# Token blocks of 256 instead of 288, and a first attention pass of 256 queries, in an attention and feed-forward kernel

## What was changed

Blocks are 256 tokens (9 of them). The first pass takes queries 0 to 255 in two tiles, the second the other 320 in three tiles of 128 rows, the last of which overlaps the one before by 64 rows. The weights of layer one arrive in a buffer that holds all sixteen chunks and whose space the low parts take over; eight semaphores count the loads. Ahead of block one, the output of the first passes goes from on-chip memory straight into the block's input. Block one waits for each chunk's split at the unit that uses it. All tiles are normalized with `tensor_tensor` on GpSimd. The first turn of the loop over batches is written out, and one more block of layer one follows the loop. `W1_FIRST` is 16, so that no chunk is left for the later split steps.

```diff
-BLK = S // 2
+BLK = 256
-PASS_TILES = [(0, 1, 2), (3, 4)]
-PASS_Q = [(0, 3 * P), (3 * P, S)]
+BASE = [min(P * i, S - P) for i in range(QT)]
+KEYS = [base + P for base in BASE]
+PASS_TILES = [(0, 1), (2, 3, 4)]
+PASS_Q = [(0, 2 * P), (2 * P, S)]
-STAGE1 = 4
+W1_SEMS = 8
+W1_FIRST = 16
 GROUPS = [
-    [[(0, 0, (0, 1, 2))],
-     [(1, 0, (1, 2)), (2, 256, (2,))]],
-    [[(0, 0, (3, 4)), (1, 192, (3, 4))],
-     [(2, 0, (3, 4)), (3, 192, (3, 4)), (4, 384, (4,))]],
+    [[(0, 0, 0), (1, P, 2 * P)]],
+    [[(0, 2 * P, 0), (3, 3 * P, S - 2 * P)],
+     [(4, 4 * P, P // 2), (1, 2 * P, P)],
+     [(2, 2 * P, 0)]],
 ]
...
-W1_SPLIT, W1_EVERY, W1_LAG, W1_AHEAD = -1.45, 0.65, 0.75, 1.0
-X_FIRST = (7.0, 7.85, 7.95)
-FIRST, SLOT = (4.8, 0.8), (2.6, 3.0)
+W1_SPLIT, W1_EVERY, W1_LAG, W1_AHEAD = -1.45, 0.55, 0.75, 1.5
+W1_LATER, W1_LATER_EVERY = 0.5, 1.5
+X_FIRST = ((7.0, 7.2), (9.0, 9.2))
+FIRST, SLOT = (4.4, 0.8), (2.75, 3.0)
...
         w_hi = sb("w_hi", [P, FC, 2 * DM], F32R)
+        with ExitStack() as early:
+            w_raw = sb("w_raw", [P, FC, 2 * DM], scope=early)
         w_lo = sb("w_lo", [P, FC, 2 * DM], F32R)
...
-                if isinstance(b, int) and b < 0 and h // 2 >= X_PARTS[-1][0]:
-
-                    sp.dma_start(x_raw[rows, h // 2, :], x_head[:, j % 2, 0:BLK]).then_inc(s_x_in[-1], 16)
-                    q0 = BLK
-                dst = x_dram[bass.ds(b + (j >= H), 1), rows, h // 2, q0:q1].rearrange("a p s -> (a p) s")
-                sp.dma_start(dst, x_head[:, j % 2, q0 - first:q1 - first]).then_inc(s_xst[h], 16)
+                if isinstance(b, int) and b < 0:
+
+                    dst = x_raw[rows, h // 2, :]
+                else:
+                    dst = x_dram[rows, h // 2, bass.ds(S * b + (S * (j >= H) + q0), q1 - q0)]
+                sp.dma_start(dst, x_head[:, j % 2, 0:q1 - q0]).then_inc(s_xst[h], 16)
...
             def load_w1(c):
-                if c >= STAGE1:
-                    w_low_wait(sp, c - STAGE1)
-                sp.dma_start(w_stage1[:, c % STAGE1, :], w1[c, :, :]).then_inc(s_wst1[c % STAGE1], 16)
+                if c >= W1_SEMS:
+                    sp.wait_ge(s_whi, c - W1_SEMS + 1)
+                sp.dma_start(w_raw[:, c, :], w1[c, :, :]).then_inc(s_w1[c % W1_SEMS], 16)
...
-                    if fresh:
-                        w_low_wait(pe, FC + fc)
+                    if fresh is not None:
+                        w_low_wait(pe, fresh + fc)
...
-            w_low_wait(pe, FC - 2)
-            w_low_wait(pe, FC - 1)
...
-            with pe.Fori(0, B - 1) as b:
+            turn_of_loop(0, 2, split=True)
+            with pe.Fori(1, B - 1) as b:
                 turn_of_loop(b, 2)
             turn_of_loop(B - 1, 1)
-            for T in (NBLK, NBLK + 1):
+            for T in (NBLK - 1, NBLK, NBLK + 1):
...
-                        t = prob[0:ROWS[i], buf, OFF[i]:OFF[i] + KEYS[i]]
-                        r = rden[0:ROWS[i], buf, i:i + 1]
-                        if i == PASS_TILES[p][0]:
-                            last = nc.gpsimd.tensor_tensor(t, t, r.to_broadcast([ROWS[i], KEYS[i]]), ALU.mult)
-                        else:
-                            last = nc.gpsimd.tensor_scalar(t, t, r, None, ALU.mult)
+                        t = prob[:, buf, OFF[i]:OFF[i] + KEYS[i]]
+                        last = nc.gpsimd.tensor_tensor(t, t, rden[:, buf, i:i + 1].to_broadcast([P, KEYS[i]]), ALU.mult)
```

More of the change, by code:

```diff
@@ L39 @@
 QT = 5
-ROWS = [min(P, S - P * i) for i in range(QT)]
-KEYS = [min(P * (i + 1), S) for i in range(QT)]
-PASS_TILES = [(0, 1, 2), (3, 4)]
-PASS_Q = [(0, 3 * P), (3 * P, S)]
+KT = (S + P - 1) // P
+BASE = [min(P * i, S - P) for i in range(QT)]
+KEYS = [base + P for base in BASE]
+PASS_TILES = [(0, 1), (2, 3, 4)]
+PASS_Q = [(0, 2 * P), (2 * P, S)]
 QW = [q1 - q0 for q0, q1 in PASS_Q]
 KW = [q1 for _, q1 in PASS_Q]
-QK_FIRST, QK_COLS = [0, QW[0]], QW[0] + KW[0]
+KTS = [(kw + P - 1) // P for kw in KW]
+QK_FIRST, QK_COLS = [0, QW[0]], [QW[0] + KW[0], KW[1] + QW[1]]
 Q_AT, K_AT = [0, KW[1]], [QW[0], 0]
-OFF = [0, P, 3 * P, 0, KEYS[3]]
-PCOLS = KEYS[3] + QT * P
+OFF = [0, P, 0, KEYS[2], KEYS[2] + KEYS[3]]
+PAD = OFF[4] + KEYS[4]
+PCOLS = OFF[4] + KT * P
 SCALE = D ** -0.5
@@ L61 @@
 RING = 4
-WIDE = KEYS[3]
+WIDE = BASE[-1]
 GROUPS = [
-    [[(0, 0, (0, 1, 2))],
-     [(1, 0, (1, 2)), (2, 256, (2,))]],
-    [[(0, 0, (3, 4)), (1, 192, (3, 4))],
-     [(2, 0, (3, 4)), (3, 192, (3, 4)), (4, 384, (4,))]],
-]
-GCOLS = [[sum(ROWS[i] for _, _, members in group for i in members) for group in groups] for groups in GROUPS]
+    [[(0, 0, 0), (1, P, 2 * P)]],
+    [[(0, 2 * P, 0), (3, 3 * P, S - 2 * P)],
+     [(4, 4 * P, P // 2), (1, 2 * P, P)],
+     [(2, 2 * P, 0)]],
+]
+GSPAN = [[(min(at for _, _, at in group), max(at + KW[p] - q0 for _, q0, at in group)) for group in groups]
+         for p, groups in enumerate(GROUPS)]
 PIECES = [
@@ L112, in tiles_before, with groups_before, group_buffer @@
     return len(PASS_TILES[1]) * min(j, H) + len(PASS_TILES[0]) * max(j - H, 0)
[L115 to L121, removed]
+def groups_before(j):
+    if j < 0:
+        return len(GROUPS[0]) * j
+    return len(GROUPS[1]) * min(j, H) + len(GROUPS[0]) * max(j - H, 0)
+TURN_TILES, TILES_BEFORE_0 = QT * H, len(PASS_TILES[0]) * H
+TURN_GROUPS, GROUPS_BEFORE_0 = sum(map(len, GROUPS)) * H, len(GROUPS[0]) * H
+def group_buffer(j, g):
+    return (GROUPS_BEFORE_0 + groups_before(j) + g) % 2
 WHEN = {
@@ L133 @@
     "q_low": ([-2.1], [-2.0]),
[L134 to L142, removed]
+    "score": ([-1.75, -1.7], [-1.6, -1.55, -1.15]),
+    "reduce": ([-1.5, -1.35], [-1.35, -1.15, -0.85]),
+    "exp": ([-1.3, -1.1], [-1.15, -0.95, -0.65]),
+    "rden": ([-0.7], [-0.5]),
+    "norm": ([-0.6], [-0.4]),
+    "turn": ([0.0], [0.0, 0.05, 0.45]),
+    "evacuate": ([0.2], [0.15, 0.25, 0.65]),
+    "pt_low": ([0.35], [0.25, 0.35, 0.75]),
+    "value": ([0.6], [0.5, 0.6, 1.0]),
     "v_high": ([-0.4], [-0.4]),
     "v_low": ([-0.2], [-0.2]),
-    "fetch": ([0.9], [1.0]),
-    "join": ([1.05], [1.15]),
-    "store_x": ([1.2], [1.3]),
+    "fetch": ([0.9], [1.15]),
+    "join": ([1.05], [1.25]),
+    "store_x": ([1.2], [1.35]),
 }
 LOADS = ("load_qk", "load_v", "load_cum")
-W1_SPLIT, W1_EVERY, W1_LAG, W1_AHEAD = -1.45, 0.65, 0.75, 1.0
-X_FIRST = (7.0, 7.85, 7.95)
-FIRST, SLOT = (4.8, 0.8), (2.6, 3.0)
+W1_SPLIT, W1_EVERY, W1_LAG, W1_AHEAD = -1.45, 0.55, 0.75, 1.5
+W1_LATER, W1_LATER_EVERY = 0.5, 1.5
+X_FIRST = ((7.0, 7.2), (9.0, 9.2))
+FIRST, SLOT = (4.4, 0.8), (2.75, 3.0)
 ACTIVATE, G_HIGH, G_LOW, SUM = 1.1, 1.6, 2.2, 0.9
@@ L180, in first_batch_steps @@
         time = W1_SPLIT + c * W1_EVERY
-        steps += [(time - W1_AHEAD, ("load_w1", c))] if c > 0 else []
-        steps += [(time, ("w_high", c)), (time + W1_LAG, ("w_low", c))]
-    steps += [(X_FIRST[0], ("load_x", 2, 0)), (X_FIRST[1], ("x_high", 2, 0)), (X_FIRST[2], ("x_low", 2, 0))]
+        steps += [(min(time - W1_AHEAD, H - 0.5), ("load_w1", c))] if c > 0 else []
+        steps += [(time, ("w_high", c)), (time + W1_LAG, ("w_low", c))] if c < W1_FIRST else []
+    for part, (high, low) in enumerate(X_FIRST):
+        steps += [(high, ("x_high", 0, part)), (low, ("x_low", 0, part))]
     return in_order(steps)
@@ L211, in refill_steps, with turn_steps @@
     return steps + [(None, FC + HALF - 1)] if T == NBLK else steps
-def turn_steps(blocks):
+def turn_steps(blocks, split=False):
     per_block, steps = len(block_steps()), []
@@ L235, in turn_steps @@
         steps.append((per_block + Y_STORE, ("store_y", 0, 0)))
+    for c in range(W1_FIRST, FC) if split else ():
+        time = W1_LATER + (c - W1_FIRST) * W1_LATER_EVERY
+        steps += [(time, ("w_high", c)), (time + W1_LAG, ("w_low", c))]
     return in_order([(time, step) for time, step in steps if step[0] not in LOADS or step[1] > 1])
 def attention_feed_forward(nc, qk, v, f, w1, w2, alpha, out):
-    x_dram = nc.dram_tensor("x_scratch", (B, P, KC, S), F32, kind="Internal").ap()
+    x_dram = nc.dram_tensor("x_scratch", (P, KC, B * S), F32, kind="Internal").ap()
     y_dram = nc.dram_tensor("y_scratch", (NBLK, P, KC, BLK), F32, kind="Internal").ap()
@@ L320, in attention_feed_forward @@
         s_xst = [sem(f"x_head_stored{h}") for h in range(H)]
-        s_wst1 = [sem(f"w1_staged{j}") for j in range(STAGE1)]
+        s_w1 = [sem(f"w1_in{j}") for j in range(W1_SEMS)]
         s_wst2 = [sem(f"w2_staged{j}") for j in range(STAGE2)]
@@ L347, in tiles, with groups @@
             return TURN_TILES * b + (TILES_BEFORE_0 + tiles_before(j))
+        def groups(b, j):
+            return TURN_GROUPS * b + (GROUPS_BEFORE_0 + groups_before(j))
         def into(b, j, per_load):
@@ L393, in store_x, with load_x1 @@
                 sp.wait_ge(s_join, number(b, j) + 1)
-                h, (first, q1) = j % H, PASS_Q[pass_of(j)]
-                q0 = first
+                h, (q0, q1) = j % H, PASS_Q[pass_of(j)]
                 rows = slice(D * (h % 2), D * (h % 2) + D)
```

(153 more changed lines are left out.)

72 lines of the change are left out of this document (32 added, 40 removed).

## What the kernel has to compute

```python
cum = np.cumsum(np.log(np.clip(f, 0.0001, 1.0)), axis=-1)
scores = scale * (q @ k.T) + cum[..., :, None] - cum[..., None, :]   # -1e9 above the diagonal
attn = softmax(scores) @ v                       # (4, 8, 576, 64)
x = attn.transpose(0, 2, 1, 3).reshape(2304, 512)
h = x @ w_in                                     # 512 -> 2048
x = (np.maximum(h, 0) + alpha * np.minimum(h, 0)) @ w_out
h = x @ w2_in
g = np.where(h >= 1, h, np.where(h <= -1, 0.0, (h + 1) ** 2 / 4))
return g @ w2_out
```

## Baseline

| what | value |
|---|---|
| median time | 1075.8 us |
| the profiled execution | 1078.35 us, its span 1076.5 us |
| TensorE matmul busy | 1021.1 us (95%), 7521 instructions |
| weight loads on TensorE | 1002.6 us (93%) |
| VectorE / ScalarE / GpSimd busy | 645.0 / 504.3 / 581.9 us |
| granted TensorE clock, mean | 0.998 of full speed |
| chain that ended last | TensorE 84%, GpSimd 6%, issue 4% |
| DMA | 75.45 MB, mean 70 GB/s, 204 and 210 GB/s in the first two fortieths |

### Its profile

The page is one execution under the profiler, slowest core; times in us unless marked ns, Lnnn a source line. Parts: engine busy times, 40 slices in busy tenths (PEclk is TensorE's granted clock), DMA queues, the critical chain, the costliest instruction groups (busy, mean ns, idle before and its releaser), DMA issues.

```text
span 1076.5 us, 23216 instructions
## 1 busy us (share of the span) xinstructions
PE 1021.1 (95%) x7521; PEld 1002.6 (93%) x7521; DVE 645.0 (60%) x1661; ACT 504.3 (47%) x1220; POOL 581.9 (54%) x597
## 2 busy tenths in 40 slices
PE   3759999999999999999999998999999999999998
PEld 2649999989999989999999998999999999999998
DVE  6857757746676576677477447555554454454554
ACT  6855657545566355575465225333333323232322
POOL 4977767647866576776578347432323323232322
PEclk9999999999999999999999999999999999999999
DMA  7742243322342232332222514010101010101000
GB/s 204 210 144 73 63 112 92 83 65 69 77 118 72 66 91 61 92 100 74 88 70 57 208 60 142 1 45 1 44 0 44 0 44 0 44 0 44 0 22 22
DMA packets 38751, 75.45 MB, mean 70 GB/s; under 512 B 5824, under 2 KB 23168, under 8 KB 38656
## 3 DMA queue, kind: packets, MB, share of 16 engines
q1 hardware_dynamic: 38656, 74.27, 23.9%
HBM read 59.95 MB, written 14.16 MB: 69 GB/s over the span
## 4 chain that ended last, share of the span: by engine, by line
PE 84%; POOL 6%; issue 4%; DVE 3%; ACT 2%; DMA 0%; SPq 0%; ACTq 0%; DVEq 0%; POOLq 0%
PE ps_u L573 37%; PE ps_u L559 33%; PE ps_t L524 5%; PE ps_o L540 4%; PE ps_s L511 3%; POOL prob L894 2%; PE ps_s L513 2%; POOL g_lo L909 1%; ACT prob L637 1%; POOL w_lo L920 1%; POOL k_ex L879 1%; POOL prob L892 0%; DVE g_tmp L778 0%; DMA w_stage<-w 0%; DVE g_tmp L793 0%
## 5 line engine op out<-in xcount | busy, mean ns | idle before, releaser
L909 POOL TENSOR_TENSOR g_lo<-g_tmp,g_hi 128x288 fp32r<-128x288 f32 x256 | 209.8, 826 | 334.9 <-ACT g_hi L661 334.9
L559 PE MATMUL ps_u<-x_hi,w_hi 128*128 128x288 f32 x1024 | 307.9, 301 | 12.3 <-POOL w_lo L920 5.8
L573 PE MATMUL ps_u<-g_hi,w_hi 128*128 128x288 f32 x1024 | 307.6, 300 | 2.3 <-POOL g_lo L909 2.3
L573 PE MATMUL ps_u<-g_hi,w_lo 128*128 128x288 f32 x1024 | 303.6, 296 | 0.0
L559 PE MATMUL ps_u<-x_lo,w_hi 128*128 128x288 f32 x1024 | 302.8, 296 | 0.0
L559 PE MATMUL ps_u<-x_hi,w_lo 128*128 128x288 f32 x1024 | 302.4, 295 | 0.0
L573 PE MATMUL ps_u<-g_lo,w_hi 128*128 128x288 f32 x1024 | 299.9, 293 | 0.0
L559 PEld LDWEIGHTS ps_u<-x_hi,w_hi 128*128 128x128 f32 x1024 | 193.3, 189 | 14.7 <-issue 9.7
L573 PEld LDWEIGHTS ps_u<-g_hi,w_hi 128*128 128x128 f32 x1024 | 193.4, 189 | 3.3 <-POOL g_lo L909 2.5
L573 PEld LDWEIGHTS ps_u<-g_lo,w_hi 128*128 128x128 f32 x1024 | 195.4, 191 | 0.3
L559 PEld LDWEIGHTS ps_u<-x_lo,w_hi 128*128 128x128 f32 x1024 | 193.6, 189 | 0.9
(11 more groups left out here) (59 smaller groups left out, 1539.2 us busy)
## 6 DMA issues: line engine op xcount, KB each, us to landing
qk_raw<-qk SPq DMA_DIRECT2D x128, 192.0 KB, 3.4
w_stage<-w SPq DMA_DIRECT2D x32, 512.0 KB, 4.4
v_raw<-v SPq DMA_DIRECT2D x32, 160.0 KB, 3.0
y_scratch<-y_sum SPq DMA_DIRECT2D x8, 576.0 KB, 3.3
y<-y_sum SPq DMA_DIRECT2D x8, 576.0 KB, 2.9
x_raw<-x_scratch SPq DMA_DIRECT2D x8, 432.0 KB, 3.5
x_raw<-y_scratch SPq DMA_DIRECT2D x8, 432.0 KB, 3.5
v_raw<-v SPq DMA_DIRECT2D x32, 96.0 KB, 3.2
```

The costliest lines, as they stand in the source:

```text
L559: last = nc.tensor.matmul(ps_u[:, u % 2, 0:BLK], w[:, fc, P * k:P * k + P], x[:, k, :], start=(k == 0 and x is x_hi and w is w_hi), stop=( ...
L573: last = nc.tensor.matmul(ps_u[:, u % 2, 0:BLK], w[:, fc, DM + P * m:DM + P * m + P], x[:, c, :], start=(c == 0 and w is w_hi and x is g_h ...
L909: nc.gpsimd.tensor_tensor(g_lo[:, fc % HALF, :], g_tmp[:, fc % RING, :], g_hi[:, fc % HALF, :].bitcast(F32), ALU.subtract).then_inc(s_glo, 1)
```

## Timing with the edit

Slower: a run takes 4.6% more time than it did.

The changed kernel takes 1126.08 us (median of 4 runs, 1123.44 to 1126.34) against 1076.12 us before on the same chip: ratio 1.0457, 95% interval 1.0438 to 1.0475. The profiled execution has a span of 1124.0 us.

What follows compares the result with a forecast made beforehand. The prediction took TensorE to bound the kernel outside the start, and the engines preparing heads and weights to bound the start. Its terms, +17 - 15 - 2, summed to about zero: 1074 us, range 1064 to 1085.

Steps and rivals of the forecast that it cites:

- Lighter normalization on GpSimd may save 2 us more of later waits: Waits after the start: cheaper normalization on GpSimd was to save 2 us beyond the gain in the start.
- outside the start TensorE runs matmul after matmul: Premise for the feed-forward layers: the kernel is bound by TensorE there, while the start is bound by engines preparing heads and weights.
- The sum: Whole kernel: +17 us on TensorE's path, -15 us in the start, -2 us of later waits, about zero.
- +7 us: Batch 0's eight first passes lose their third tile, about 1 us of TensorE each, moved from idle start into busy part.
- +10 us: Feed-forward: nine blocks in two layers make 6912 matmuls instead of 6144, 824 instead of 814 us.
- 119.2 ns a matmul: Feed-forward: estimated cost of a 256-column matmul, its columns at 2.4 GHz plus some 12.5 ns.
- -13 to -17 us: Start: block one's first matmul was to begin at 60 to 64 us instead of 77.1 us.
- The way to the slow side: Start stays bound by 8 MB of weights and the chain of heads, begins only at 69 us: about 1083 us.
- counterpart: Fast side: block one starting at 55 us was to give 1066 us.

## Review

### Why the prediction was wrong

It gave 1074 us, 1064 to 1085; measured were 1126.08 us. The main cause is the new split of the passes, with the order of steps made for it. With 256 queries in the first pass, the second pass of every head has three tiles (384, 512 and 576 keys) instead of two, all of which must run beside one block, and TensorE waits for the other engines there and, behind some of these waits, works at half clock. With the old split and its order of steps put back, in blocks of 256 and with all else of the change, the kernel took 1091.72 us: 34 of the 50 us. The smaller block accounts for the other 16 us: with blocks of 288 and the old split the kernel took 1073.49 us. Whether another order of steps would carry three tiles was not tried.

- **"Lighter normalization on GpSimd may save 2 us more of later waits"** is the step that failed, and with it the premise that outside the start TensorE runs matmul after matmul. Normalization did get lighter (46.0 + 127.9 = 173.9 us on GpSimd before, 125.7 us after). But the waits were taken over from the old order of steps, as if the new one could only have fewer. The seven blocks that carry attention took 169.9 us more than seven blocks without it before, and 207.2 us more after. The sum had +7 us of work and -2 us of waits for this difference of 37.3 us, of which 4.5 are more matmul work, 20.7 more idle time of TensorE and an estimated 11 the clock. The largest wait (13.3 us in all, 2.6 before) was that of the tile of 576 keys, which needs both score banks and so both reductions before it; VectorE came to these late, behind work that waited for ScalarE. When that tile was cut to 512 keys and one bank, the kernel took 1104.13 us, 22 us less, with 64 keys and so 2.5 us of TensorE's work left out. The Trainium skill's page "PSUM — Partial Sum Buffer", section "The four PSUM rules", limits a matmul's output to one bank, 512 float32 columns. The kernel keeps to it, with 576 keys written as twice 288; no run here tests the limit.
- **The clock** was not in the sum. Its mean over the seven blocks was 0.98 after 1.00, an estimated 11 us; in one place TensorE was busy for 2.1 of 4 us and ran at 0.50 right after. With the old split the mean was 1.00 again.
- **"+10 us" for more and smaller matmuls** had the mechanism and not the size. A block without attention takes 46.4 us at 256 tokens and 51.1 us at 288, so 18 and 16 of them differ by 17.6 us. The estimate of 119.2 ns a matmul was near in the hidden units (11.51/96 = 119.9 ns); the output units take 11.74/96 = 122.3 ns, since a few matmuls start late: one begins 0.20 us after the one before it and not 0.12 us (901.63 and 901.83 us). Why these start late was not tried. With the old split and blocks of 288 the kernel took 1073.49 us, some 18 us less than with blocks of 256, which shows this term nearly by itself. The Trainium skill's page "TensorE: Matmul & The Clock Gate", section "Back-to-back issue gap", gives columns / 2.4 GHz + 2.5 ns for a matmul in isolation, which is 109.2 and 122.5 ns here, and says that a stream with weight loads differs. These float32 matmuls, each with its own weight load, took 119.9 and some 132.5 ns, so the measurement decides. By the page's formula the term would be an estimate of +2 us.
- **"-13 to -17 us" from the start** gave -8: block one began at 68.9 us and not at 60 to 64. ScalarE and VectorE were as busy from 20 to 60 us as before (33.6 and 34.4 of 40 us), because more of the weights were split in that time (14 chunks' high parts instead of 10). With the weights loaded later block one began 2 us earlier, and the time did not fall; the rest of the shortfall was not isolated.
- **"+7 us" for attention work moved out of the start** was an estimated 4.5 us by columns.

The way to the slow side that was named, a start at 69 us, came true to the microsecond, and its 1083 us were still 43 us short: it priced the wrong stage. (Its counterpart does not add up: a start at 55 us gives 1069 us by the same sum, not 1066.) What stays open is the remainder of the three-tile pass: with the third tile in one bank the seven blocks still take 19.1 us more than with the old split, 2.1 us of it work by columns. TensorE idles 22.2 us there instead of 9.3; the trace names waits for the output sums (4.6 us) and for one head's low part (3.9 us) among it. What makes these waits was not tried.

### What to carry to other kernels

When work is shifted between the stages of a statically ordered kernel, price the stage that receives it: lay out one period of its steps on each engine, with the buffers (here two PSUM banks and three tiles), before counting what the other stage saves. The waits in the old trace say nothing about an order that the old trace did not run. A tile that needs all buffers of a ring turns every earlier tile into its predecessor, and cutting a tile at the bank's width can be worth more than its columns. A busy share of 60% on an engine (VectorE, in both kernels) is no proof of slack, since what counts is when its instruction comes round.

### What the runs showed of the hardware

In the changed kernel TensorE waited eight times, 1.5 to 1.9 us each, for VectorE's score reductions. Behind four of these waits its granted clock fell to half for 3.4 us; behind the other four it stayed at 1.00. With the old split these waits went from 13.3 to 1.5 us in all and the mean clock of the seven blocks from 0.98 to 1.00. VectorE's low part of the queries (64x320) took 0.49 us in some places and 1.61 us in others in the same kernel; the long one ran beside a 1.42 us instruction of GpSimd on the keys (254.23 and 254.06 us). All ten of the 32 that took over 1.3 us ran beside that instruction. Whether the one makes the other was not tried.
